# Turning the spatial weights: from TensorE transposes to block-placed transfers and a VectorE turn

**Profile.** How to read it: one execution, slowest core, us unless ns; L and a number is a source line. 1 busy time by engine, 2 the same in 40 slices (tenths; PEclk the granted TensorE clock), 3 DMA queues, 4 the chain that set the end, 5 groups by cost and what they waited for, 6 DMA issues and landing times.

```text
span 1233.0 us, 20629 instructions
## 1 busy us (share of the span) xinstructions
PE 1216.7 (99%) x8265; PEld 1048.9 (85%) x8265; DVE 544.8 (44%) x1169; ACT 318.3 (26%) x617; POOL 272.0 (22%) x367
## 2 busy tenths in 40 slices
PE   6999999999999999999999999999999999999998
PEld 5878888888888888888888888889989988998997
DVE  5354554463453563453552122155634642562452
ACT  4442211221111121211221121034323332432422
POOL 4571142242332342333231041040000000000000
PEclk9999999999999999999999999999999999999999
DMA  9563243242342351441410301030310210211001
GB/s 230 121 127 64 58 111 65 73 106 51 88 102 41 91 110 28 100 103 26 110 50 29 127 35 35 3 109 1 95 60 1 78 52 26 71 42 43 1 9 69
DMA packets 197215, 84.49 MB, mean 69 GB/s; under 512 B 168064, under 2 KB 177920, under 8 KB 197120
## 3 DMA queue, kind: packets, MB, share of 16 engines
q1 hardware_dynamic: 133088, 53.55, 17.0%
q0 software_dynamic: 10656, 23.61, 6.6%
q10 hardware_dynamic: 53376, 6.02, 3.4%
HBM read 57.13 MB, written 25.95 MB: 67 GB/s over the span
## 4 chain that ended last, share of the span: by engine, by line
PE 96%; SPq 1%; DMA 1%; DVE 1%; ACTq 0%; issue 0%; ACT 0%
PE acc L1338 24%; PE hid L1323 24%; PE acc L1191 15%; PE hid L1191 9%; PE side L1191 9%; PE side L1200 3%; PE side L1233 2%; PE side L1219 2%; PE side L1282 2%; PE side L1266 1%; PE side L1226 1%; SPq L525 1%; DMA k_pro<-in_k 1%; PE side L1229 0%; DMA qn<-in_q 0%; PE hid L1200 0%
## 5 line engine op out<-in xcount | busy, mean ns | idle before, releaser
L988 DVE SCALAR_TENSOR_TENSOR hidl<-hid,hidh 128x512 fp32r<-128x512 f32 x108 | 74.3, 688 | 224.9 <-ACT hidh L781 224.9
L1338 PE MATMUL acc<-hidh,w2h 128*128 128x512 f32 x432 | 171.8, 398 | 0.0
L1338 PE MATMUL acc<-hidh,w2l 128*128 128x512 f32 x432 | 168.7, 390 | 0.0
L1338 PE MATMUL acc<-hidl,w2h 128*128 128x512 f32 x432 | 168.6, 390 | 0.0
L781 ACT ACTIVATE hidh<-hid 128x512 fp32r<-128x512 f32 x108 | 64.6, 598 | 344.1 <-PE hid L1323 344.1
L658 POOL DMA_DIRECT2D vn<-in_v x126 | 77.0, 621 | 91.9 <-PE side L1282 91.8
L1338 PEld LDWEIGHTS acc<-hidh,w2l 128*128 128x128 f32 x432 | 81.2, 188 | 17.2
L1338 PEld LDWEIGHTS acc<-hidh,w2h 128*128 128x128 f32 x432 | 81.2, 188 | 16.9
L1323 PE MATMUL hid<-uh_a,w1h 128*128 128x512 f32 x240 | 94.9, 396 | 0.0
L1338 PEld LDWEIGHTS acc<-hidl,w2h 128*128 128x128 f32 x432 | 81.2, 188 | 15.5
L1323 PE MATMUL hid<-uh_a,w1l 128*128 128x512 f32 x240 | 93.7, 390 | 0.0
(11 more groups left out here) (301 smaller groups left out, 2732.0 us busy)
## 6 DMA issues: line engine op xcount, KB each, us to landing
x2l_raw<-x_scratch SPq DMA_DIRECT2D x32, 256.0 KB, 5.0
out<-out_tile SPq DMA_DIRECT2D x32, 256.0 KB, 2.0
vn<-in_v POOLq DMA_DIRECT2D x126, 64.0 KB, 2.5
kn<-in_k SPq DMA_DIRECT2D x448, 16.0 KB, 2.1
p_scratch<-prob POOLq DMA_DIRECT2D x24, 256.0 KB, 2.5
prob<-p_scratch POOLq DMA_DIRECT2D x96, 64.0 KB, 2.4
qn<-in_q ACTq DMA_DIRECT2D x324, 16.0 KB, 2.1
w1l_raw<-in_moe_w_ch SPq DMA_DIRECT2D x6, 512.0 KB, 5.1
```

The costliest lines, as they stand in the source:

```text
L988: return nc.vector.scalar_tensor_tensor(lo, src, 0.0, hi.bitcast(F32), op0=ALU.max, op1=ALU.subtract)
L1338: last = nc.tensor.matmul(acc[:, c, :], w, x, start=(f == 0 and e == 0), stop=(f == KF - 1 and e == len(ops) - 1))
```

**Timings so far.**

| what | value |
|---|---|
| time, median of 3 runs | 1235.84 us (1235.23 to 1239.23) |
| the profiled execution's own time | 1234.86 us, its span 1233.0 us |
| TensorE busy | 1216.7 us (99%), granted clock 1.00 |
| VectorE, ScalarE, GpSimd busy | 544.8, 318.3, 272.0 us (44%, 26%, 22%) |
| chain that ended last | 96% on TensorE |
| `w_spatial` load issued | 695.97 us, landed 5.9 to 6.4 us later |
| transposes of WT.0 to WT.4 | 20, started from 706.4 to 719.8 us |
| transposes of WR.0 and WR.1 | 5, started from 722.6 (weight load) to 726.1 us |

**Reference program.**

```python
# x: (8, 576, 512), from block-diagonal attention and a token/channel MLP before
h = np.maximum(x @ w_in, 0.0)
u, v = h[..., :512], h[..., 512:]
v_n = (v - mean(v)) / np.sqrt(var(v) + 1e-06)
v_s = np.einsum('ts,bsd->btd', w_spatial, v_n) + b_spatial[None, :, None]   # w_spatial: 576 x 576
return ((u * v_s) @ w_out).astype(np.float32)
```

**Patch.**

`w_spatial` no longer goes through TensorE and PSUM. SyncE reads it in 20 transfers, four for each of five tiles; each takes a strip of 32 columns and lays its eighteen 32x32 blocks in a row (each block row is a run of 128 bytes in DRAM), which puts every block at its turned place. VectorE then turns the 32x32 blocks of a whole tile in place with one instruction of 128 x 576. ScalarE copies the high part, and VectorE subtracts in place for the low part. This is done in block `j = 7` at groups 14 to 18, one tile each. The remainder tile is loaded twice, into both halves of the partitions. Since the raw tiles now share the place of the low ones, the load of `w_out` no longer waits for WR.1.

```diff
+    TURNS_W = {14: 0, 15: 1, 16: 2, 17: 3, 18: 4}
...
-        return side + jobs(0, SPATIAL.get(g, ""))
+        return side
...
+        wsl_raw, _ = place("wsl_raw", [P, KS, S], F32, at)
         wsl, at = place("wsl", [P, KS, S], F32R, at)
         wsrem_h, at = place("wsrem_h", [P, S], F32R, at)
+        wsrem_raw, _ = place("wsrem_raw", [P, S], F32, at)
         wsrem_l, at = place("wsrem_l", [P, S], F32R, at)
...
# SyncE
             sp.wait_ge(side_full, number["UB", B - 1, KC - 1])
-            sp.dma_start(ws_raw[:, 0:KS, :],
-                         w_spatial[0:KS * P, :].rearrange("(t p) s -> p t s", p=P)).then_inc(ws_loaded, DMA)
-            sp.dma_start(ws_raw[0:REM, KS, :], w_spatial[KS * P:S, :]).then_inc(ws_loaded, DMA)
+            for t in range(NT):
+                for z in range(P // BLK):
+                    c0 = t * P + z * BLK % rows(t)
+                    sp.dma_start(spatial_raw(t)[z * BLK:(z + 1) * BLK, :].rearrange("r (q c) -> r q c", c=BLK),
+                                 w_spatial[:, c0:c0 + BLK].rearrange("(q r) c -> r q c", r=BLK)
+                                 ).then_inc(ws_loaded[t], DMA)
...
-            sp.wait_ge(side_full, number["WR", 0, 1])
             sp.dma_start(woutl_raw[:, :, :], ...)
...
# ScalarE (the PSUM copies of WT and WR go)
+            def spatial_first(t):
+                act.wait_ge(ws_turned, t + 1)
+                nc.scalar.copy(spatial_high(t), spatial_raw(t)).then_inc(ws_hi, 1)
...
+                    if j == B - 1 and g in TURNS_W:       # after hidden(j, f) of the group
+                        spatial_first(TURNS_W[g])
...
# VectorE (the PSUM subtractions of WT and WR go)
+            def turn_spatial(t):
+                dve.wait_ge(ws_loaded[t], P // BLK * DMA)
+                raw = spatial_raw(t).bitcast(U32)
+                nc.vector.transpose(raw, raw).then_inc(ws_turned, 1)
+
+            def spatial_rest(t):
+                dve.wait_ge(ws_hi, t + 1)
+                low(spatial_low(t), spatial_raw(t), spatial_high(t)).then_inc(ws_lo, 1)
...
+                    if j == B - 1 and g - 1 in TURNS_W:   # before hidden(j, f) of the group
+                        spatial_rest(TURNS_W[g - 1])
+                    if j == B - 1 and g in TURNS_W:
+                        turn_spatial(TURNS_W[g])
...
# TensorE (the 25 transposes go)
-                elif kind == "WT":
-                    if t == 0:
-                        pe.wait_ge(ws_loaded, 2 * DMA)
-                    for s in range(KS):
-                        last = nc.tensor.transpose(bank[:, s * P:s * P + n], ws_raw[0:n, t, s * P:(s + 1) * P],
-                                                   ident[0:n, 0:n])
-                elif kind == "WR":
-                    ...
...
+            pe.wait_ge(ws_lo, NT)                          # before phase 2
```

More of the change, by code:

```diff
@@ L74, in build @@
     REST = {4: "UB.0 UB.1", 5: "UB.2 UB.3"}
-    SPATIAL = {9: "WT.0", 10: "WT.1", 11: "WT.2", 12: "WT.3", 13: "WT.4", 14: "WR.0", 15: "WR.1"}
+    TURNS_W = {14: 0, 15: 1, 16: 2, 17: 3, 18: 4}
     def behind(j, g):
@@ L103, in build @@
     CW_EARLY = 2
-    TWO_PART = ("PV", "M", "UA", "UB", "WT", "WR")
+    TWO_PART = ("PV", "M", "UA", "UB")
     SEQ = list(PRO)
@@ L221, in build @@
         wsh, at = place("wsh", [P, KS, S], F32R, at)
+        wsl_raw, _ = place("wsl_raw", [P, KS, S], F32, at)
         wsl, at = place("wsl", [P, KS, S], F32R, at)
         wsrem_h, at = place("wsrem_h", [P, S], F32R, at)
+        wsrem_raw, _ = place("wsrem_raw", [P, S], F32, at)
         wsrem_l, at = place("wsrem_l", [P, S], F32R, at)
         woutl_raw, _ = place("woutl_raw", [P, KC, C], F32, at)
-        woutl, _ = place("woutl", [P, KC, C], F32R, at)
-        ws_raw, at = place("ws_raw", [P, NT, S], F32, at)
+        woutl, at = place("woutl", [P, KC, C], F32R, at)
         bias, at = place("bias", [P, S], F32, at)
@@ L349, in build @@
         x2_stored = sem("x2_stored")
-        ws_loaded = sem("ws_loaded")
+        ws_loaded = [sem(f"ws_loaded{t}") for t in range(NT)]
+        ws_turned = sem("ws_turned")
+        ws_hi = sem("ws_hi")
+        ws_lo = sem("ws_lo")
         win_loaded = sem("win_loaded")
@@ L517, in x2_piece, with spatial_raw, spatial_high, spatial_low @@
             return slice(0, KC), slice(2 * WHOLE, 2 * S)
+        def spatial_raw(t):
+            return wsl_raw[:, t, :] if t < KS else wsrem_raw[:, :]
+        def spatial_high(t):
+            return wsh[:, t, :] if t < KS else wsrem_h[:, :]
+        def spatial_low(t):
+            return wsl[:, t, :] if t < KS else wsrem_l[:, :]
         block = ctx.enter_context(nc.Block())
@@ L741, in side_job @@
                 act.wait_ge(side_full, full_no[job])
-                n = rows(t) if kind in ("TQ", "TK", "PT", "PV", "WT") else P
+                n = rows(t) if kind in ("TQ", "TK", "PT", "PV") else P
                 bank = banks[BANKS[job][0]]
@@ L762, in side_job @@
                     nc.scalar.copy(uh[j % 2][:, t, at_:at_ + s1 - s0], bank[:, 0:s1 - s0]).then_inc(part_hi, 1)
-                elif kind == "WT":
-                    nc.scalar.copy(wsh[:, :, t * P:t * P + n], grouped[:, :, 0:n]).then_inc(part_hi, 1)
-                elif kind == "WR":
[L766 to L769, removed]
+            def spatial_first(t):
+                act.wait_ge(ws_turned, t + 1)
+                nc.scalar.copy(spatial_high(t), spatial_raw(t)).then_inc(ws_hi, 1)
             def exponentials(b, t):
@@ L1249, in side_job @@
                 bank = banks[BANKS[job][0]]
-                n = rows(t) if kind in ("TQ", "TK", "SC", "PT", "PV", "WT") else P
+                n = rows(t) if kind in ("TQ", "TK", "SC", "PT", "PV") else P
                 if kind in ("TQ", "TK"):
```

**After the run.** New time over old: 0.9955, so close to no change.

| | before | changed |
|---|---|---|
| time, median | 1235.78 us (1235.23 to 1239.23, 5 runs) | 1230.85 us (1230.30 to 1231.33, 5 runs) |
| span of the profiled execution | 1233.0 us | 1229.0 us |
| ratio, 95% interval | | 0.9955 (0.9941 to 0.9970) |

The change made the kernel faster: by 4.9 us (0.40%) between the medians, by 0.45% in the ratio of all runs, into which one run of 1239.23 us of the kernel before enters. The forecast was 3.0 us, 0.24%. Two later comparisons of the same two kernels gave 0.9968 (0.9955 to 0.9980) and 0.9968 (0.9957 to 0.9980), with medians of the changed kernel of 1231.47 and 1231.51 us against 1235.29 and 1235.48 us: 3.8 and 4.0 us, 0.32%.

What follows compares the result with a forecast made beforehand. The prediction took TensorE to bound the kernel where the change acts, with the added work off the path. Removing its transposes gave 1235.84 - 3.0 = 1232.8 us, with a range of 1230.5 to 1236.0 us.

Steps and rivals of the forecast that it cites:

- Where the gain would come from: Block 7's changed stretch: TensorE is always busy, so only transposes leaving its order shorten the time, by 2.9 to 3.0 us.
- What they cost: Around WT.0, matmul starts 0.91 us apart against 0.44 undisturbed: four transposes cost about 0.46 us.
- The sum: TensorE's transposes: six jobs of four at 0.44 to 0.46 us and one single of some 0.2, 2.9 to 3.0 us.
- The step of 0.222 us: TensorE's undisturbed time per matmul, from 90 matmuls in 20 us; two steps make 0.44 us.
- The added work is off the path: Work given to VectorE, ScalarE and the queues in block 7 is free as long as no hidden block comes late.
- issuing a transfer: The 20 block transfers: issuing one of 576 packets might take 1 to 2 us, against a median 0.43 for 128.
- The chain of a tile: Turn, copy and subtraction take about 2.3 us per tile, within the 5.3 us between two hidden blocks.
- the 4 us of room: The last tile is wanted at about 734 us, with some 4 us of slack.
- The way to the other side: Transfers over 10 us too late stall VectorE, then TensorE by some 8 us: about 1241 us; slower by over 0.3%, chance 0.07.

Runs made afterwards that it cites:

- a variant of the changed kernel: The changed kernel with each tile's VectorE turn done five times: 1240.88 us, ratio 1.0044 to the kernel before.

**Why the prediction was wrong.**

The forecast was 1232.8 us, 3.0 us less, and "within 0.3%" twice as likely (0.62) as "faster by over 0.3%" (0.31). The kernel measured 1230.85 us against 1235.78, 4.9 us less, ratio 0.9955 (0.9941 to 0.9970), so it was faster by over 0.3%; it was 3.8 and 4.0 us less in two repeats, ratio 0.9968 both times, which is too near to 0.3% to say on which side it lies.

**Where the gain would come from: right.** The claim was that only TensorE's 25 transposes lie on the path. Leaving them out of the kernel before, with nothing else changed, shortened the stretch from hidden block 5 to 11 of block 7 from 36.07 to 32.64 us, just as the whole change did, and took the kernel to 1231.77 us. Putting 25 transposes back into the changed kernel made it 36.08 us and 1235.10 us, ratio 1.0000 (0.9992 to 1.0009). The main cause of the measured gain is thus shown: 25 fewer TensorE transposes, 3.43 us.

**What they cost: the first step that failed.** The sum had six places of four transposes at 0.44 to 0.46 us and a single one at 0.2, 2.9 to 3.0 us. Measured by the starts of hidden blocks on ScalarE, which lie 5.44 us apart where only matmuls run between them, four places with four full transposes cost (6.42 + 6.40 - 2 x 5.44)/2 = 0.97 us a pair, 0.485 each; WT.4 (four of 64 rows) with WR.0 (four of 128 rows) cost 6.54 - 5.44 = 1.10 us, which leaves about 0.61 for WT.4; and the lone transpose of WR.1, of 64 rows, 5.83 - 5.44 = 0.39 us. They add up to 3.43 us. Two errors make the missing 0.4 to 0.5 us. A place was priced from the two matmul starts around it, which leaves out about 0.03 us that is spread over the matmuls behind, 0.1 to 0.2 us in all. And the change to 64 rows was not priced: WT.4 was taken for a place like the others and WR.1 for 0.2 us, 0.3 us too little together. With idle transposes put into the changed kernel, places with a single full one cost 0.15 us each, places with a single one of 64 rows some 0.42 us: with these the weights didn't load under the matmul ahead, and the transpose started 0.32 us after it and not 0.23. The one transpose that was thought to be almost free was nearly as dear as four. (The step of 0.222 us, from 90 instructions counted in 20 us, was slightly off too: 24 steps take 5.44 us, 0.227 each. It moved nothing.)

**The start of the kernel: the step that was missing.** The forecast took 1235.84 us as fixed and compared its sum with a bound of 3.7 us (0.3%); chance between runs had no term. The first pair of medians differed by 4.93 us, of which 3.43 us lies in the changed stretch. The changed kernel's profile was 0.45 us ahead at the start of block 1, before anything that differs had run. Over three profiles of each kernel that start lay at 142.47 to 143.48 us before and at 142.46 to 144.04 us after, so this part was chance. The medians themselves move as much: the kernel before came out at 1235.1 to 1236.1 us in seven sets of 5 to 28 runs, the changed one at 1230.9, 1231.5 and 1231.5 in three. That the first result was a whole microsecond better than the repeats, and so clearly over 0.3%, was luck.

**What stays open.** In the two repeats the gain was 3.8 and 4.0 us, 0.4 to 0.5 more than the stretch shows. Phase 2 took 424.67 to 424.70 us in the changed kernel and 424.78 to 424.91 in the one before, which is 0.1 to 0.2 us; it lies behind TensorE's last matmul, and its cause was not looked for. The part from block 1 to hidden block 5 of block 7, which no edit touches, took 563.95 to 564.00 us in the changed kernel's three profiles and 563.96, 564.76 and 564.74 us in those of the kernel before. Much of that 0.8 us is TensorE standing idle for up to 0.51 us ahead of the attention matmuls that read `vn`, in blocks 2 and 4, and one profile of a variant of the changed kernel has such a gap at the same place (0.33 us, 564.34 us for the part). Of the 112 recorded runs of the kernel before 29 lie more than 1 us above their median of 1235.4 us, of the changed kernel's 17 none above theirs of 1231.5; but with the transposes put back into the changed kernel 4 of 11 do, and with them left out of the kernel before 3 of 11. Whether the kernel before falls into such small delays more often is thus not settled. The trace before supports a forecast of 3.4 us, 0.28%, once the 64-row places are priced; by that estimate "over" and "within 0.3%" would have been about equally likely.

**The added work is off the path: right, with less room than was said.** A turn of 576 columns took 0.77 us (0.8 was forecast), issuing a transfer 0.50 us (1 to 2 was feared), and all 20 were issued by 706.1 us, 12 us before the first was wanted. The chain of a tile was put at 2.3 us, but three of five took 1.3 to 1.8 us longer, since the subtraction took 2.1 to 2.56 us instead of 0.76 while GpSimd split `w_in`. With `w_in` loaded first, GpSimd was done before, and all five subtractions took 0.75 to 0.76 us. This is as the Trainium skill has it (SBUF — State Buffer, Who interferes with whom): a VectorE instruction with two SBUF inputs contends with a GpSimd one that reads SBUF. The trace agrees, 0.76 against 2.1 to 2.56 us; the kernel before had its first operand in PSUM, and its subtraction at 717.54 us, beside the same GpSimd work, took 0.69 us for 512 columns. The late hidden block 9 used 2 of the 4 us of room.

**The way to the other side: right in kind, and too dear.** The forecast had late transfers stalling VectorE and TensorE by 8 us. Loads issued 27 us later cost 4.28 us in the stretch (1236.26 us in all); the room took up the rest. Of these, 2.74 us were the late start after a wait of 2.58 us, and 1.53 us came from slower matmuls behind it, with a granted clock of 0.50 for some 3 us. The forecast's stall had no such term.

**What to carry to other kernels.**

Where TensorE is the limit and never waits, price a small job by the distance between two marks several jobs apart (here the starts of a regular ScalarE instruction; over the changed stretch their distance repeated to 0.01 us), and not by the gap of the two instructions around it: the gap gave 0.46 us and the marks 0.49, and a single transpose of 64 rows cost 0.4 us, nearly as much as four of 128. Before a change of 0.3% is judged, cut the profile at such marks: the part that the edit touches repeated to 0.01 us, while the opening varied by 1.6 us between three profiles of the same kernel. And when work moves to an engine with slack, look at what runs beside it, and keep TensorE from waiting even once: 2.6 us of waiting cost 4.3.

**What the runs showed of the hardware that was not expected.**

- TensorE's transposes of 128 x 128 fp32 in one go cost 0.10 to 0.11 us each in a stream of matmuls (0.15 us for one, 0.49 for four, 0.89 for eight), with about 0.04 us for going to them and back; 25 in one place cost 3.09 us and in seven places 3.44.
- A lone transpose of 64 rows between matmuls of 128 cost 0.39 to 0.44 us. Its weight load began 0.01 us ahead of it, that of a 128-row one 0.23 us ahead.
- After a wait of 2.58 us the matmuls stepped by 0.43 us (granted clock 0.50) for about 3 us, and then by 0.23 again.
- In the opening TensorE ran four transposes in either 1.06 or 0.60 us at the same place of the program, from one execution to the next.
- Twenty strided reads of w_spatial in runs of 128 bytes, 72 KB each, took 0.50 us to issue and landed 2.0 to 3.5 us after.
